# Third-tile scores behind the second up product, a new first step of block 0, and one drain

## The diff under test

In a step of two slices the scores of tile 2 are issued behind the second up product rather than ahead of it. Block 0 begins with a step of two slices and then two of one, where it began with two of one. GpSimd drains ahead of the stores of the last expert. The index of an output store is made ahead of its rows, and the store waits for both. In the last block the transposes of the first expert tile's rows stand ahead of the last down product, behind all steps, and the reads of that tile behind the last slice. On ScalarE the first weight piece of the next expert is ahead of the first ReLU.

```diff
     if first:
-        return [(0,), (1,)] + [(j, j + 1) for j in range(2, NJ, 2)]
+        return [(0, 1), (2,), (3,)] + [(j, j + 1) for j in range(4, NJ, 2)]
@@ store_y, GpSimd
                 pool.wait_ge(idx_ready, s + 1)
+                pool.wait_ge(y_out, s + 2)
@@ the last expert's stores, GpSimd
             stores(E - 2)
+            pool.drain()
             first, n = stores(E - 1)
@@ block_of, TensorE
-                    if more:
+                    late = len(js) > 1
+                    if more and not late:
                         scores(n + 1, 2, after)
...
                         mlp_up(t, js[1], par)
+                    if more and late:
+                        scores(n + 1, 2, after)
...
-                    if t == NB - 1 and i == 6:
-                        transpose_slot(0)
                 if t == NB - 1:
+                    transpose_slot(0)
                     mlp_down(t, NJ - 1)
@@ block_of, ScalarE (VectorE alike with slot_lo and keep_gates)
                     if t == NB - 1 and i == 7:
+                        hidden(t, js[1])
                         slot_hi(0)
-                        hidden(t, js[1])
@@ tile, ScalarE
+                pieces(0)
                 relu(s, 0)
-                pieces(0)
@@ rows_y, VectorE
-                dve.wait_ge(y_done, s + 2)
                 dve.wait_ge(gi_ready, s + 1)
...
+                dve.tensor_copy(out_idx[:, :], gi_cur[:, 1:2]).then_inc(idx_ready, 1)
+                dve.wait_ge(y_done, s + 2)
                 dve.tensor_scalar(yrow[:, :], yps[:, :], gi_cur[:, 0:1], None, ALU.mult).then_inc(y_out, 1)
-                dve.tensor_copy(out_idx[:, :], gi_cur[:, 1:2]).then_inc(idx_ready, 1)
                 dve.wait_ge(idx_ready, s + 1)
+                dve.wait_ge(y_out, s + 2)
                 keep_gates(s + 1)
```

## The computation

```python
scores = np.where(is_sink | in_window, scale * q @ k.T, -1e9)
a = softmax(scores)                          # 32 heads, 3072 tokens
x = concat_heads(a @ v)                      # (3072, 512)
h = np.maximum(x @ w_in, 0.0)                # 512 -> 2048
x = h * h @ w_out                            # 2048 -> 512
e_idx = np.argmax(x @ w_gate, axis=1)        # 8 experts, top 1
for e in range(8):
    m = e_idx == e
    out[m] = gate[m] * eom[m, e] * (np.maximum(x[m] @ w1[e], 0.0) @ w2[e])   # 512 -> 1024 -> 512
```

## The kernel as it stood

| what | before |
|---|---|
| time, median of 3 runs | 1112.81 us (1110.01 to 1113.72) |
| the profiled execution: its own time, its span | 1109.31 us, 1107.8 us |
| granted TensorE clock, mean | 0.993 |
| busy: TensorE, VectorE, ScalarE, GpSimd | 1078.1, 687.3, 545.6, 281.6 us |
| chain that ended last | TensorE 88%, VectorE 5%, ScalarE 2% |
| 0 to 30 us: TensorE, VectorE, ScalarE busy | 23.24, 15.78, 16.22 us |
| 30 to 60 us: the same | 25.75, 23.82, 20.89 us |
| 60 to 160 us: the same | 98.61, 83.74, 68.10 us |
| 160 to 700 us: the same | 538.54, 392.79, 293.21 us |
| 700 to 760 us: the same | 58.84, 34.55, 25.29 us |
| 760 to 1090 us: the same | 328.98, 134.16, 121.17 us |
| 1090 to 1108 us: the same | 4.14, 2.44, 0.75 us |

### One profiled run, no edit

One profiled execution on the slowest core, in us unless ns is written; L12 is line 12 of the kernel. 1 busy time (PEld: TensorE's weight loads), 2 busy tenths in 40 slices (PEclk: granted clock), 3 DMA queues, 4 the chain that ended last, 5 costly groups with the idle time before them and its releaser, 6 DMA issues.

```text
span 1107.8 us, 18065 instructions
## 1 busy us (share of the span) xinstructions
PE 1078.1 (97%) x5820; PEld 934.0 (84%) x5821; DVE 687.3 (62%) x1608; ACT 545.6 (49%) x1304; POOL 281.6 (25%) x448
## 2 busy tenths in 40 slices
PE   7899999999999999999999999999999999999995
PEld 5789899899999999989989989887777887778883
DVE  5788877867876876787886745654835224652221
ACT  5677655655565564665564533442724224552221
POOL 4523223432423332333242320104312001310000
PEclk9999999999999999999999999999999999999998
DMA  8443212312211222131222023327745112811110
GB/s 206 126 153 127 75 45 65 99 49 57 91 60 50 85 62 62 57 94 44 75 72 66 27 103 117 116 76 287 245 145 189 38 38 84 292 33 47 38 35 22
DMA packets 43913, 103.94 MB, mean 94 GB/s; under 512 B 10302, under 2 KB 17342, under 8 KB 43840
## 3 DMA queue, kind: packets, MB, share of 16 engines
q1 hardware_dynamic: 29184, 52.38, 16.1%
q0 software_dynamic: 11632, 39.62, 9.8%
q10 hardware_dynamic: 3024, 11.01, 3.1%
HBM read 87.75 MB, written 16.29 MB: 94 GB/s over the span
## 4 chain that ended last, share of the span: by engine, by line
PE 88%; DVE 5%; ACT 2%; issue 2%; DMA 1%; SPq 0%; POOL 0%; DVEq 0%; POOLq 0%; ACTq 0%
PE triple L789 23%; PE triple L803 22%; PE triple L1002 14%; PE triple L979 12%; PE double L713 3%; PE triple L760 3%; PE double L818 2%; PE triple L748 1%; PE triple L725 1%; PE double L989 1%; PE triple L957 1%; PE triple L989 1%; PE double L811 1%; DVE wset L1323 1%; PE double L739 1%
## 5 line engine op out<-in xcount | busy, mean ns | idle before, releaser
L789 PE MATMUL triple<-xthi,wset 128*128 128x384 f32 x1024 | 289.8, 342 | 0.6 <-DVE xtlo L1411 0.5
L803 PE MATMUL triple<-wset,h2hi 128*128 128x512 f32 x768 | 247.7, 403 | 0.2 <-DVE h2lo L1418 0.2
L789 PEld LDWEIGHTS triple<-xthi,wset 128*128 128x128 f32 x1024 | 188.5, 188 | 6.0 <-DVE xtlo L1411 3.3
L1002 PE MATMUL triple<-wset,eht 128*128 128x512 f32 x672 | 175.1, 402 | 1.0 <-DVE eht L1542 1.0
L789 PE MATMUL triple<-xtlo,wset 128*128 128x384 f32 x512 | 173.3, 338 | 0.0
L979 PE MATMUL triple<-wset,ext 128*128 128x512 f32 x672 | 167.0, 397 | 0.0
L803 PEld LDWEIGHTS triple<-wset,h2hi 128*128 128x128 f32 x768 | 136.7, 189 | 23.4 <-DVE h2lo L1418 0.7
L1130 ACT ACTIVATE r<-triple 128x384 f32<-128x384 f32 x128 | 62.4, 487 | 185.1 <-PE triple L789 185.0
L803 PE MATMUL triple<-wset,h2lo 128*128 128x512 f32 x384 | 151.6, 395 | 0.0
L979 PEld LDWEIGHTS triple<-wset,ext 128*128 128x128 f32 x672 | 124.2, 188 | 26.1
L1002 PEld LDWEIGHTS triple<-wset,eht 128*128 128x128 f32 x672 | 121.8, 189 | 27.5 <-issue 3.4
(11 more groups left out here) (194 smaller groups left out, 1628.3 us busy)
## 6 DMA issues: line engine op xcount, KB each, us to landing
raw_qk<-qk SPq DMA_DIRECT2D x55, 454.0 KB, 3.3
stage<-w_exp POOLq DMA_DIRECT2D x48, 512.0 KB, 5.5
xg<-expert_rows SPq DMA_DIRECT2D x29, 257.0 KB, 2.7
raw_v<-v SPq DMA_DIRECT2D x55, 128.0 KB, 2.2
mlp_stage<-w_mlp ACTq DMA_DIRECT2D x13, 512.0 KB, 4.0
stage<-w_exp SPq DMA_DIRECT2D x8, 512.0 KB, 6.5
stage<-w_exp ACTq DMA_DIRECT2D x8, 512.0 KB, 3.7
raw_vs<-vs SPq DMA_DIRECT2D x8, 256.0 KB, 3.1
```

What stands on the lines that cost most here:

```text
L789: mm = pe.matmul(up[j % 2][:, 0:BT], w_in[:, a, j // 2, c, P * (j % 2):P * (j % 2) + P], xt[par][b][:, c, :], start=c == 0 and (a, b) == P ...
L803: mm = pe.matmul(acc[q][:, :], h2[a][:, j % 2, P * q:P * q + P], w_out[:, b, j, :], start=j == 0 and (a, b) == PASSES[0], stop=j == NJ - 1 ...
L1002: mm = pe.matmul(yps[:, :], eht[a][:, P * c:P * c + P], w2[par][:, b, c, :], start=c == 0 and (a, b) == PASSES[0], stop=c == FC - 1 and (a ...
```

## A guess before measuring

TensorE was taken to bound the kernel, busy 538.54 of 540 us in the steady blocks. The sum was 1112.8 + 28 (sink steps) + 15 (plain steps) - 5 (gains), about 1151; predicted 1150 us, range 1125 to 1172.

## Measured

New time over old: 1.0466, so slower.

The changed kernel took 1163.36 us (median of 6 runs, 1160.69 to 1165.15), the kernel before 1111.4 us beside it. The ratio is 1.0466, 95% interval [1.0446, 1.0486]: 52 us slower.

The account below looks back on a forecast made before the run.

Parts of the forecast that it names:

- The two steps with sink products: Steps with sink products: second sink product waits for the second slice's ReLU, about 1.8 us, 0.5 more with sink transposes; 28 us.
- The plain steps: Steps without sink products: transposes needing the sum of values wait 0.4 us each over some 36 steps; 15 us.
- the delay of 2.06 us: Time of the second up product in a step, by which the third tile's scores were to come later.
- a slack of 1.64: In one plain step, from the sum of values' end at 407.04 to the load of its transposes at 408.68.
- The gains: Block 0's new first step wins up to about 4 of 4.25 us idle, tail changes under 1; 5 us off.
- The way to the other side: Other engines run ahead, no sink product or transpose waits, only the start's gain remains: 1108 us; faster by over 0.3%: 0.06.

## Looking back

### Why the prediction was right, and where it was off

The forecast was 1150 us in a range of 1125 to 1172; measured were 1163, 52 us above the kernel before. The main cause is the one that was named: TensorE is full in the steady blocks, so moving the third tile's scores behind the second up product could only open waits, and it did. Leaving the scores early and keeping all else of the change took 1102.5 us against 1163.4, so the late scores cost 60.9 us; everything else wins 9.

*The two steps with sink products, forecast 28 us over seven blocks.* They cost 39.9 us: with the scores early in those steps alone the kernel took 1123.5 us. The waits themselves were sized well. A second sink product waited 2.1 to 2.3 us for the ReLU that ScalarE reaches only behind the late exponentials and the split of the queries; 1.8 had been estimated. In the step whose sink transposes are copied too, the wait came at the first sink product, not the second, and for the low part of the sinks, made behind the same exponentials: 2.8 us, where the forecast had 2.3. Two things were left out. The transposes of the sinks, no longer preceded by the third tile's scores, waited about 1 us for an earlier exponential. And the clock: behind the first sink wait nine matmuls ran at a granted clock of 0.54. One steady block took 96.2 us, and 89.9 with the scores early in its sink steps: 6.3 us where the forecast had 4, of which 4.95 are idle time of TensorE and 1.35 longer busy time. That longer busy time, at the lower clock, is what the term lacked most.

Also, the last of the seven blocks with attention work has no next scores in its sink steps, so six blocks pay and not seven: the last went from 84.8 us to 85.7 only.

That the order on the other engines causes the waits was tested: with the sinks' copy and the ReLU moved ahead of the late exponentials the waits at the sink products went and 24.3 of the 39.9 us came back. The rest stayed: in each steady block the next block's first up product then waited 2.1 to 2.2 us for inputs that VectorE made late, and the transposes of the sinks still waited 1 us.

*The plain steps, forecast 15 us.* They cost 21.0 us (1123.5 against 1102.5), but spread otherwise than the forecast had it; that its term came near is in part luck. It reckoned 0.4 us from each of some 36 steps (the code has 41), the delay of 2.06 us less a slack of 1.64 read in one step. In the steady blocks the transposes that were to wait hardly did: over the six plain steps of one block their slack had been 1.5 to 2.3 us and was 0.05 to 1.4 in the changed kernel. It shrank by 0.6 to 2.0 us and never to nothing. In three of the six steps VectorE made up for most of the delay: in the kernel before it had waited 1.7 to 1.8 us behind the third tile's mask for TensorE's transposes of the rows of the block before, and with the later mask this wait is gone. The forecast's words that an earlier stall may let it catch up were right, but had no number.

What the plain steps lost in a steady block is 1.9 us, and the waits there stand ahead of scores and values, 0.7 us each. Block 0 alone lost 13.2 us: there the splits of the MLP's weights stand between the late scores and the next keys, and moving these splits ahead of the late mask and exponentials gave 5.0 to 6.7 us back. Of the 13.2 us TensorE was idle for 5.8 and busy longer for 7.4, at a granted clock of 0.94 against 1.00: the clock that the forecast left out is in this term too. The forecast had no term for block 0's extra load; it had read a single slack, from a steady block. (The block lengths add up to 23.7 us and not 21.0; the execution with early scores that was profiled began block 0 some 3.6 us later than the other, and why is open.)

*The gains, forecast 5 us: up to 4 from block 0's new first step and under 1 from the tail.* They were 9 us, and the shares were the wrong way round. With early scores the new first step moved block 0 from 98.6 to 99.5 us: no gain. (With late scores it does give some back: block 0 takes 116.7 us with it and 120.7 without.) The forecast took the idle time from 30 to 60 us as what this step could win, without a wait that it removes. The drain, which the forecast put outside the steady work and gave nothing, wins 8.2 us by itself: the kernel before with that one line took 1103.3 us against 1111.5. It shortens the stretch from the last scaling of rows to the end from 13.5 to about 5 us. The table of the profile before had that stretch, 18 us with TensorE busy for 4.1, and the forecast did not ask what filled it.

*The way to the other side, that no product would wait: 1108 us.* The waits came in both sink steps of the steady blocks and in block 0, so it did not arise; without the late scores the time is 1102.5 us.

By size: 1111.5 + 39.9 + 21.0 - 9.1 = 1163.3 us. The forecast's costs were 18 us too small and its gains 4 us too small, so its errors cancelled in part.

### What to carry to other kernels

When a product is moved later on a full engine, follow what the other engines hold behind it in program order, up to the next product that waits for any of it; it need not be the moved product's own reader. Price a wait of a few microseconds on TensorE together with the slower clock that can follow it (here 0.54 behind one of 2.8 us), and read the slack in the block with the heaviest side load, not in one good step. Look at the end of the span too: here one drain ahead of the last stores, 8.2 us by itself, was the only part of the change that was shown to pay without the late scores.

### What the runs showed that was not expected

- The end of the program. In the kernel before, the last output store is issued by GpSimd at 1096.08 us and lands 2.5 us later, and about 9 us pass until the end with no record of work. With a drain on GpSimd ahead of the last expert's stores, while TensorE is still busy, these 9 us are gone (4.95 us from last scaling to end, alone; 4.8 with the whole change). That the drain does it is shown; what GpSimd does in that time isn't in the records.
- The clock falls behind some waits and not others of much the same length: behind the 2.8 us wait it was 0.54, behind the 2.1 us wait of the next step 1.00, as the windows of the kernel after show for the matmuls that follow that second wait:

```profile
242.40:246.00 3.60, 1.69 (x14) 1.45 (x13) 2.40 (x7) 2.51 (x7) 0.61 (x1) 1.00 0.00 0
246.00:250.00 4.00, 4.00 (x20) 3.14 (x19) 3.78 (x8) 1.65 (x4) 0.00 (x0) 1.00 0.39 116
```

- The parts of the change do not simply add: the late scores cost 60.9 us with the rest of it and 66 alone. Block 0 with its new first step is 4.0 us of that difference; the rest was not taken apart.
